# Block transposes on VectorE for six of eighteen attention units, and first combinations on GpSimd

## What was changed

For units 9, 11, 12, 14, 15 and 17, q and k are loaded as 32-wide blocks: partitions hold every second token of a quarter, in six transfers for q and six for k (runs of 128 bytes instead of 256). VectorE's transpose of 32x32 blocks then writes qT and kT straight to SBUF; the scores take their rows and columns in an exchanged order for these units. TensorE's eight transposes and ScalarE's two copies are left out for them. The eight first combinations of x go from VectorE to GpSimd, each in two halves of 128x384. The waits of loads, copies and banks count accordingly.

```diff
+    Q32 = 32
+    BLOCKED = (9, 11, 12, 14, 15, 17)
...
+    def qk_loads(unit):
+        return (8 if straddles(unit) else 6) if unit in BLOCKED else loads(unit)
+
+    def quarter(c, dh):
+        return (dh, 3 - dh)[c]
...
+            def load_blocked(x, dst, unit, loaded):
+                batch, chunk = divmod(2 * unit, NCH)
+                for tb in range(2):
+                    to = dst[:, tb * HALF:(tb + 1) * HALF]
+                    if chunk + 1 < NCH:
+                        at = chunk * CH + tb
+                        sp.dma_start(to[Q32:3 * Q32, :].rearrange("p (h d) -> p h d", h=H),
+                                     x[batch, :, at:at + 2 * CH - 1:2, Q32:HD].rearrange("h t d -> t h d")
+                                     ).then_inc(loaded, 16)
+                    for c, dh in ((0, 0), (1, 0)) if chunk + 1 < NCH else ((0, 0), (1, 0), (0, 1), (1, 1)):
+                        batch_c, chunk_c = divmod(2 * unit + c, NCH)
+                        p0, at = quarter(c, dh) * Q32, chunk_c * CH + tb
+                        sp.dma_start(to[p0:p0 + Q32, :].rearrange("p (h d) -> p h d", h=H),
+                                     x[batch_c, :, at:at + CH - 1:2, dh * Q32:(dh + 1) * Q32].rearrange("h t d -> t h d")
+                                     ).then_inc(loaded, 16)
+
+            def load_q(unit):
+                slot = unit % RING
+                if unit - RING in BLOCKED:
+                    sp.wait_ge(qT_copied, unit - RING + 1)
+                elif unit >= RING:
+                    sp.wait_ge(qT_done, whole(unit - RING))
+                (load_blocked if unit in BLOCKED else load)(q, qk_raw(slot)[0], unit, q_loaded[slot])
...
             for unit in range(2 * RING + 1, UNITS):
                 load_v(unit - RING)
-                load_qk(unit)
+                load_q(unit)
+                if unit == UNITS - 1:
+                    load_v(unit - RING + 1)
+                load_k(unit)
...
+            def combine(out, in0, in1, op):
+                for k in range(2):
+                    last = nc.gpsimd.tensor_tensor(out[:, k, :], in0[:, k, :], in1[:, k, :], op)
+                last.then_inc(t_made, 1)
+
+            def make_first_t(step):
+                raw, (t1, t2, t4) = x_raw(0), t_raw(0)
+                if step % 2 == 0:
+                    pool.wait_ge(attn_done, FIRST_T + step + 4)
+                if step == 0:
+                    pool.wait_ge(ab_done, 2 * G1)
+                    pool.wait_ge(x_hi_done, 2 * UPT)
+                    pool.wait_ge(x_ready, 2 * UPT)
+                    combine(raw, x_block(x_hi, 0, 0, 1), x_block(x_lo, 0, 0, 1), ALU.add)
...
             for i in range(FIRSTS):
                 rest_first(i)
-            sums(0)
-            sums(1)
+            for step in range(T_MAKES):
+                make_first_t(step)
+                if step == 3:
+                    sums(0)
+                if step == 5:
+                    sums(1)
...
                         for h in range(2):
-                            rows, half = slice(h * HD, (h + 1) * HD), h ^ cc
+                            row, col = (cc, h) if u in BLOCKED else (h, cc)
+                            rows, half = slice(row * HD, (row + 1) * HD), h ^ cc
+                            at = slice((2 * r + col) * CH, (2 * r + col + 1) * CH)
...
                 merged_half(t, r, 0)
-                transpose_qk(p + 5)
+                if p + 5 not in BLOCKED:
+                    transpose_qk(p + 5)
                 merged_half(t, r, 1)
...
                 exp(p + 4)
-                if p + 5 < UNITS:
+                if p + 5 < UNITS and p + 5 not in BLOCKED:
                     copy_qk(p + 5)
...
+            def in_blocks(x):
+                return x.rearrange("p (b h d) -> p b h d", b=2, h=H)
+
+            def by_block(x):
+                return x.rearrange("p (h t b) -> p b h t", h=H, b=2)
+
+            def turn_qk(u):
+                dve.wait_ge(scores_done, u)
+                dve.wait_ge(q_loaded[u % RING], qk_landed(u))
+                nc.vector.transpose(by_block(qT), in_blocks(qk_raw(u % RING)[0])).then_inc(qT_copied, 1)
+                dve.wait_ge(k_loaded[u % RING], qk_landed(u))
+                nc.vector.transpose(by_block(kT), in_blocks(qk_raw(u % RING)[1])).then_inc(kT_copied, 1)
...
-                if FIRST_T <= p < FIRST_T + T_MAKES:
-                    make_first_t(p - FIRST_T)
+                if p + 5 in BLOCKED:
+                    turn_qk(p + 5)
```

More of the change, by code:

```diff
@@ L82, in landed, with qk_landed, whole, whole_before @@
         return 16 * sum(loads(n) for n in range(slot, unit + 1, RING))
+    def qk_loads(unit):
+        return (8 if straddles(unit) else 6) if unit in BLOCKED else loads(unit)
+    def quarter(c, dh):
+        return (dh, 3 - dh)[c]
+    def qk_landed(unit):
+        return 16 * sum(qk_loads(n) for n in range(unit % RING, unit + 1, RING))
+    def whole(unit):
+        return sum(n not in BLOCKED for n in range(unit + 1))
+    def whole_before(unit):
+        return max(n for n in range(unit) if n not in BLOCKED)
     with ExitStack() as ctx:
@@ L328, in load @@
                                  by_token(x, 2 * unit + i, 2 // n)).then_inc(loaded, 16)
-            def load_qk(unit):
[L331 to L337, removed]
+            def load_blocked(x, dst, unit, loaded):
[13 more added lines that the diff above has]
+                                     ).then_inc(loaded, 16)
@@ new lines, in load_q, with load_k @@
+            def load_q(unit):
[5 more added lines that the diff above has]
+                (load_blocked if unit in BLOCKED else load)(q, qk_raw(slot)[0], unit, q_loaded[slot])
+            def load_k(unit):
+                slot = unit % RING
+                if unit - RING in BLOCKED:
+                    sp.wait_ge(kT_copied, unit - RING + 1)
+                elif unit >= RING:
+                    sp.wait_ge(kT_done, whole(unit - RING))
+                (load_blocked if unit in BLOCKED else load)(k, qk_raw(slot)[1], unit, k_loaded[slot])
@@ L393, in _ @@
             sp.dma_start(coef[:, 4:6], b.partition_broadcast(P)).then_inc(coef_loaded, 16)
-            for unit in range(UNITS - RING, UNITS):
+            for unit in range(UNITS - RING + 1, UNITS):
                 load_v(unit)
@@ L497, in rest_w2 @@
                 last.then_inc(w2_ready, 1)
+            def combine(out, in0, in1, op):
[11 more added lines that the diff above has]
+                    combine(raw, x_block(x_hi, 0, 0, 1), x_block(x_lo, 0, 0, 1), ALU.add)
+                if step == 1:
+                    pool.wait_ge(t_made, 1)
+                    combine(t1, raw, x_block(x_hi, 0, 0, 0), ALU.subtract)
+                if step == 2:
+                    pool.wait_ge(t_made, 2)
+                    combine(t1, t1, x_block(x_lo, 0, 0, 0), ALU.subtract)
+                if step == 3:
+                    combine(t4, x_block(x_hi, 0, 1, 1), x_block(x_lo, 0, 1, 1), ALU.add)
+                if step == 4:
+                    pool.wait_ge(t_made, 4)
+                    combine(t2, t4, t1, ALU.subtract)
+                if step == 5:
+                    combine(raw, t4, raw, ALU.subtract)
+                if step == 6:
+                    pool.wait_ge(t_made, 6)
+                    combine(t4, x_block(x_hi, 0, 1, 0), t2, ALU.subtract)
+                if step == 7:
+                    pool.wait_ge(t_made, 7)
+                    combine(t4, t4, x_block(x_lo, 0, 1, 0), ALU.add)
             for i in range(FIRSTS):
                 rest_first(i)
-            sums(0)
-            sums(1)
+            for step in range(T_MAKES):
+                make_first_t(step)
+                if step == 3:
+                    sums(0)
+                if step == 5:
+                    sums(1)
             rest_ws(0)
@@ L554, in transpose_q @@
             def transpose_q(u):
-                pe.wait_ge(q_loaded[u % RING], landed(u % RING, u))
+                pe.wait_ge(q_loaded[u % RING], qk_landed(u))
                 if u > 0:
-                    pe.wait_ge(qT_copied, u)
+                    pe.wait_ge(qT_copied, whole_before(u) + 1)
                 if u > 2 * RING:
@@ L562, in transpose_k @@
             def transpose_k(u):
-                pe.wait_ge(k_loaded[u % RING], landed(u % RING, u))
+                pe.wait_ge(k_loaded[u % RING], qk_landed(u))
                 if u > 0:
-                    pe.wait_ge(kT_copied, u)
+                    pe.wait_ge(kT_copied, whole_before(u) + 1)
                 if u > 2 * RING:
@@ L583, in scores @@
                     for cc in range(2):
-                        at = slice((2 * r + cc) * CH, (2 * r + cc + 1) * CH)
                         for h in range(2):
-                            rows, half = slice(h * HD, (h + 1) * HD), h ^ cc
+                            row, col = (cc, h) if u in BLOCKED else (h, cc)
+                            rows, half = slice(row * HD, (row + 1) * HD), h ^ cc
```

(14 more changed lines are left out.)

## The computation

```python
# q, k, v: (4, 8, 576, 64); chunks of 64 tokens
scores = scale * np.matmul(q_c, k_c.transpose(0, 1, 2, 4, 3))
scores = scores - np.max(scores, axis=-1, keepdims=True)
attn = np.exp(scores)
attn = attn / (np.sum(attn, axis=-1, keepdims=True) + 1e-09)
out = np.matmul(attn, v_c)
...
x = np.ascontiguousarray(attn_out.transpose(0, 2, 1, 3)).reshape(B * S, H * D)   # 2304 x 512
a = x @ w_a
b = x @ w_b
x = (a * b @ w_out)                    # F = 1536
...
h = x @ w_in                           # F = 2048
P = a[0] + a[1] * h + a[2] * h2 + a[3] * h3
Q = 1.0 + np.abs(b[0]) * np.abs(h) + np.abs(b[1]) * h2
out = (P / (Q + 1e-06)) @ w_out
```

## Baseline

| what | value |
|---|---|
| time, median of 3 runs | 881.4 us (881.07 to 881.46) |
| profiled execution, its time and its span | 881.21 us, span 879.4 us |
| TensorE matmul busy | 873.4 us (99%) |
| VectorE / ScalarE / GpSimd busy | 668.9 / 504.8 / 404.0 us (76 / 57 / 46%) |
| chain that ended last | TensorE 97%, DMA 2%, SyncE queue 1% |
| DMA busy share, first six of 40 slices (22 us each), tenths | 9 9 9 5 2 1 |
| moved in them, GB/s | 202 201 198 111 62 40 |
| VectorE busy in them, tenths | 5 6 7 7 8 6 |
| q and k loads, 256 KB each | median 4.4 and 4.9 us from issue to landing |

### One profiled run, no edit

One profiled execution on the slowest core, in us unless ns is written; L12 is line 12 of the kernel. 1 busy time (PEld: TensorE's weight loads), 2 busy tenths in 40 slices (PEclk: granted clock), 3 DMA queues, 4 the chain that ended last, 5 costly groups with the idle time before them and its releaser, 6 DMA issues.

```text
span 879.4 us, 14920 instructions
## 1 busy us (share of the span) xinstructions
PE 873.4 (99%) x5860; PEld 829.7 (94%) x5860; DVE 668.9 (76%) x888; ACT 504.8 (57%) x769; POOL 404.0 (46%) x482
## 2 busy tenths in 40 slices
PE   8999999999999999999999999999999999999998
PEld 7999999999999999999999998998998999999997
DVE  5677865666766667565564989988899899988887
ACT  5656654444444454444535788876666676665562
POOL 0320245999989899979984155300321023300000
PEclk9999999999999999999999999999999999999999
DMA  9995212222222222232211300011000200000002
GB/s 202 201 198 111 62 40 71 72 69 58 67 73 62 71 72 67 66 109 62 71 49 49 108 1 1 1 30 66 1 1 1 96 1 1 0 1 37 37 37 108
DMA packets 104406, 53.40 MB, mean 61 GB/s; under 512 B 58896, under 2 KB 96016, under 8 KB 104336
## 3 DMA queue, kind: packets, MB, share of 16 engines
q1 hardware_dynamic: 104336, 52.45, 22.5%
HBM read 47.71 MB, written 4.72 MB: 60 GB/s over the span
## 4 chain that ended last, share of the span: by engine, by line
PE 97%; DMA 2%; SPq 1%; issue 0%; DVE 0%
PE ps L633 40%; PE ps L684 25%; PE ps L875 23%; PE ps L551 2%; DMA y<-in_k 2%; PE ps L614 1%; SPq L327 1%; PE ps L622 1%; PE ps L621 1%; PE ps L780 1%; PE ps L626 1%; PE ps L784 1%; PE ps L781 1%; PE ps L588 1%; PE ps L673 0%; SPq L349 0%
## 5 line engine op out<-in xcount | busy, mean ns | idle before, releaser
L633 PE MATMUL ps<-x_hi,w 128*128 128x384 f32 x864 | 230.4, 336 | 0.0
L875 PE MATMUL ps<-w,g_hi 128*128 128x512 f32 (+1 forms) x584 | 178.3, 388 | 0.0
L495 POOL TENSOR_TENSOR w<-w 128x256 fp32r<-128x256 f32 x64 | 69.5, 1109 | 209.3 <-ACT w L1026 209.3
L633 PEld LDWEIGHTS ps<-x_hi,w 128*128 128x128 f32 x864 | 157.0, 188 | 1.7
L633 PE MATMUL ps<-x_lo,w 128*128 128x384 f32 x432 | 144.7, 335 | 0.0
L684 PE MATMUL ps<-x_hi,w 128*128 128x384 f32 x480 | 133.9, 334 | 0.0
L875 PEld LDWEIGHTS ps<-w,g_hi 128*128 128x128 f32 x584 | 108.5, 188 | 20.6
L633 PE MATMUL ps<-g_hi,w 128*128 128x384 f32 x480 | 126.6, 334 | 0.0
L875 PE MATMUL ps<-w,g_lo 128*128 128x512 f32 (+1 forms) x292 | 113.2, 389 | 0.0
L480 POOL TENSOR_TENSOR w<-w 128x256 fp32r<-128x256 f32 x112 | 85.9, 803 | 51.6 <-ACT w L1013 50.5
L1417 DVE TENSOR_TENSOR y<-y,ps 128x384 f32<-128x384 f32 x120 | 65.0, 552 | 52.7 <-PE ps L633 52.7
(11 more groups left out here) (127 smaller groups left out, 1635.8 us busy)
## 6 DMA issues: line engine op xcount, KB each, us to landing
w<-in_moe_w_out SPq DMA_DIRECT2D x31, 256.0 KB, 3.4
out<-y SPq DMA_DIRECT2D x17, 256.0 KB, 2.0
y<-in_q SPq DMA_DIRECT2D x16, 256.0 KB, 4.4
y<-in_k SPq DMA_DIRECT2D x16, 256.0 KB, 4.9
y<-in_v SPq DMA_DIRECT2D x16, 256.0 KB, 4.6
w<-in_moe_w_a SPq DMA_DIRECT2D x16, 256.0 KB, 3.1
w<-in_moe_w_b SPq DMA_DIRECT2D x16, 256.0 KB, 3.5
w<-in_moe_w_in SPq DMA_DIRECT2D x16, 256.0 KB, 4.0
```

The source lines that it names most:

```text
L495: last = nc.gpsimd.tensor_tensor(lo[:, at:at + HALF], raw[:, at:at + HALF], hi[:, at:at + HALF], ALU.subtract)
L633: last = nc.tensor.matmul(dst, left, right, start=n == 0, stop=n == 3 * len(pairs) - 1)
L875: last = nc.tensor.matmul(to, left[:, 2 * (m % 2) + e, u * P:(u + 1) * P], w_row[:, cols], start=start and e + i == 0, stop=stop and e == ...
```

## Timing with the edit

The kernel needs nearly the same time, 0.15% more.

The changed kernel takes 882.91 us (median of 22 runs, 880.72 to 883.94) against 881.23 us before (22 runs, 880.88 to 882.07): ratio 1.0015, interval 1.0009 to 1.0021. It is slower by 1.7 us where 4.6 us less was forecast. The profiled execution, 881.58 us with a span of 879.8 us, is among its fastest.

What follows compares the result with a forecast made beforehand. TensorE, busy 99% of the span, was taken to bound the kernel. 881.4 - 5.2 (transposes gone) + 0.6 (VectorE's side) = 876.8 us, between 875.7 and 879.6 us; faster by over 0.2%: 0.83.

Steps and rivals of the forecast that it cites:

- What leaves TensorE: Attention stage: the eight q and k transposes, 0.87 us per period, leave TensorE in six periods, 5.2 us in all.
- VectorE's two passes and its chain: Attention stage: two VectorE passes per blocked unit, 0.7 us each; 0.26 us missing in three periods; 0.6 us off altogether.
- GpSimd takes the combinations without cost: GpSimd has idle time for the eight combinations that leave VectorE; its concurrent work may lengthen some passes.
- The step that failed: SyncE's queue: twelve q and k loads per blocked unit at 0.56 us, 6.7 us; 18 us lead; should keep up.
- The prediction's way to a slower kernel: SyncE's queue: issues at 1.07 us need 93 us against 55 us of TensorE; ends near 896 us; slower: 0.07.

## Looking back

### Why the prediction was wrong

The kernel became slower, 882.91 against 881.23 us (ratio 1.0015, 1.0009 to 1.0021), where 876.8 us was forecast. The main cause is SyncE's queue: with six small transfers for each q and k of the six units, the loads of units 9 to 17 and what stands between them are 94 issues of 0.72 us; the queue works without a pause from 38 to 106 us, and loads that TensorE needs come late. In the profiled execution TensorE waited 2.4 and 3.0 us for v of units 10 and 13. With q and k of the six units loaded in one transfer each (misplaced data) the kernel took 877.24 us; with two transfers each, still in runs of 128 bytes, 877.04 us.

- **What leaves TensorE: right.** The forecast was eight transposes of 0.87 us in six periods, 5.2 us. The periods became 5.85 us instead of 6.73 us.
- **VectorE's two passes and its chain: right in kind, too small in size, and not where it was expected.** The passes were put at 0.7 us each and took 0.70 and 0.67 us. The chain to the softmax share (the probabilities that TensorE transposes next) was to cost TensorE 0.6 us, a little in each of three shortened periods. With the queue relieved VectorE's side cost 1.0 and 1.4 us in the two kernels traced, nearly all in periods that keep their transposes, and where its passes ran beside GpSimd's (the share 0.94 us instead of 0.69, the low part of a * b 1.43 us instead of 0.55). 881.2 - 5.2 + 1.0 = 877.0 us, which is what the kernels with fewer issues took (877.04 and 877.24 us).
- **GpSimd takes the combinations without cost: right by themselves.** Moved alone, they changed nothing (881.19 against 881.29 us). They did lengthen VectorE's passes, and with the shorter periods TensorE waits for that; it is part of the 1.0 to 1.4 us above.
- **The step that failed: "At 0.56 us each that is 6.7 us; slots come free three periods, about 18 us, before their use, and every third unit stays whole, so it should keep up".** It counted twelve loads of q and k for a unit, and concluded that the queue keeps up. Two things were wrong in it. The price was that of an issue to a resting queue; here the mean was 0.72 us: the 94 issues took 68.1 us, where at 0.56 us they would have taken 52.6 us, against some 55 us of TensorE's periods. And the lead of 18 us was counted for q and k from the moment their slots are free, as if the queue were free then too. By that lead even the 68 us would have been hidden (68 - 55 = 13 us, less than 18). But the queue was not free: it still worked off the crowded start, and v stands in the same queue, behind the twelve loads of the unit ahead of it. The load of v of unit 13 was issued at 76.8 us before, 19 us ahead of its use at 96.2 us. In the changed kernel its issue ended at 94.1 us, while TensorE was ready for it at 94.6 us and had it at 97.6 us. What had to be added up was the queue's own time, load by load in program order, against the time each load is wanted.
- **The prediction's way to a slower kernel was right in mechanism and far off in size.** It was the same queue with every issue priced at 1.07 us, 93 us for units 9 to 17, and came to 896 us. The measured 68 us (with the four weight loads between) overran the time by only some microseconds. Between 0.56 and 1.07 us lay the whole outcome, and with them 17 chances in 100 were given to everything but a gain of more than 0.2%.
- **What was not considered: the end is almost independent of the gain.** When the queue paces the stage, TensorE's 5.2 us are swallowed. The small loads alone, in the kernel before with all else as it was, cost 2.2 us (883.42 us); the change with its gain ended at 882.91 us. Issuing v of units 10 and 13 ahead of k of units 12 and 15 left 882.78 us: k of unit 15 became the late one. With three units instead of six the queue rests again and the kernel takes 878.38 us, 2.9 us faster than before.
- **The rest is scatter from run to run, in part the clock's; how much is open.** The profiled execution explains only 0.4 us of the 1.7 us: about 5.3 us gained, 5.4 us waited for v, and some 0.4 us by which VectorE's passes stretched two periods. The other runs were mostly slower at a lower mean granted clock: 3 runs at 1.0 took 880.7 to 881.6 us, 13 at 0.998 had a median of 882.75 us (881.24 to 883.94), 6 at 0.996 one of 883.46 us. In the kernel with v issued earlier one trace shows such a run: after waits of 2.7 and 1.0 us TensorE's matmuls start 0.32 us apart instead of 0.17 for 3 us, the lower level of its clock, about 1.5 us lost. The clock is not all of it: runs at 0.998 differ by 2.7 us among themselves, and with the small loads alone the runs scattered by 3.1 us at a clock of 1.0 throughout. So it is likely that the lateness of the loads varies too, and a longer wait could be behind both the time and the clock. The Trainium skill, "TensorE: Matmul & The Clock Gate", Part 1, says that the clock's gate passes either half or all of the pulses, by how busy the engine has been; the trace agrees, with a granted clock of 0.88 and 0.83 as the mean of two stretches that hold both levels. That the clock fell in the slower runs of the changed kernel is read from their mean clocks; none of them was traced.

The price of an issue is also on a page. The Trainium skill, "DMA: Bandwidth & Descriptors", section "Why a DMA increments its semaphore by 16 and not by 1", gives 512 sequencer cycles for a plain copy instruction on "previous generations", without naming this chip and without the data's transfer. "Trainium Kernel Development and Optimization" in the Trainium skill, section "NeuronCore Architecture", lists SyncE at 1.2 GHz, so that would be an estimate of 0.43 us for each issue. The traces agree in kind: a load of 256 KB was issued in 0.37 us and one of 32 KB in 0.45 us at the least. The mean of 0.72 us in a busy queue is the measured one and decides.

### What to carry to other kernels

A load cost its issuing queue about the same time here whether it moved 32 KB or 256 KB (medians of 0.62 and 0.63 us), so a layout that needs more and smaller loads must be paid in queue time. List the loads in program order, give each the price of a busy queue (0.72 us here), and compare when each would be out with when it is wanted, for the innocent loads behind them too. If the sum comes near the time that the consumer leaves, change only as many units as fit (here three of six) or make the loads fewer; the one reordering that was tried did not help. Whether another engine's queue could have issued some of the loads was not tried. A consumer that gets faster gains almost nothing once the queue paces it, and waits of some 3 us can cost TensorE its clock as well, as one trace shows. Work that is moved to GpSimd also moves what stands behind it in GpSimd's program, and may land beside VectorE's passes that TensorE waits for.

### What was not expected of the hardware

- Runs of 128 bytes instead of 256 cost the kernel nothing measurable: 877.04 us with them and 877.24 us without, with 116,885 packets in all against 104,405. The transfer engines were busier from 52 to 110 us (0.59 against 0.46) and had room for it.
- The granted clock was 1.0 in all 11 runs of the kernel with the small loads alone, whose trace has waits of up to 1.4 us. In the two kernels whose traces have waits near 3 us it was lower in most runs (19 of 22 and 8 of 10), but not in every one: the profiled execution of the changed kernel waited 2.98 us and kept it.
- While GpSimd ran, VectorE's share took 0.94 us instead of 0.69, its pass over 8 elements per partition 0.59 us instead of 0.17, and the low part of a product over 128x384 took 1.43 us instead of 0.55. With the combinations moved alone the share again took 0.94 us beside GpSimd and 0.69 us without.
